# A ten-unit weight ring, spread transposes and a last unit in four pieces, in the expert stage of a fused kernel

### What is the reference?

```python
def _moe2_ref(x, phi, w1, w2):          # x 1536x512, phi 512x32, w1 8x512x1024, w2 8x1024x512
    logits = x @ phi
    d = softmax(logits, axis=0)         # over tokens; cut: max, exp, sum + 1e-9
    slot_input = (d.T @ x).reshape(8, 4, 512)
    for e in range(8):
        h = np.maximum(slot_input[e] @ w1[e], 0.0)
        slot_out[e] = h @ w2[e]
    c = softmax(logits, axis=1)         # over slots
    return c @ slot_out.reshape(32, 512)
```

### What was edited?

The ring has ten buffers; the tenth, `wet`, lies where `xT` was, and unit 9 is sent to it once the logits have been computed from `xT`. The three parts of the transposed combination weights alternate between two banks and stand between units of layer 1; the transpose of the first hidden values comes after unit 4, that of the second after unit 8. The last unit's four transfers signal a semaphore each, and its matmuls go expert by expert, each waiting for its own transfer.

```diff
@@ -76,7 +76,8 @@
     W_LO = (5, 7, 9, 10)
     NEARLY = 4
     NWEB = 2
-    NRING = NEARLY + NCK + NWEB
+    NRING = NEARLY + NCK + NWEB + 1
+    LAST = 4 * NG * 2 - 1
 
     ctx = ExitStack()
     with ctx:
@@ -95,7 +96,13 @@
         coef = sb("coef", [P, 8])
         absb = sb("absb", [P, 2])
         qconst = sb("qconst", [P, 1])
-        x = sb("x", [P, KD, B * S])
+        xs = ExitStack()
+        x = sb("x", [P, KD, B * S], F32, xs)
+        xs.close()
+        hrel = sb("hrel", [P, NG, F2])
+        hT = sb("hT", [P, NG, KF2, P])
+        cT = sb("cT", [3 * SLOTS, NTILE, P], F32R)
+        beside = sb("beside", [P, KD * B * S - NG * F2 - NG * KF2 * P - NTILE * P])
         phi_sb = sb("phi_sb", [P, KD, SLOTS])
 
 
@@ -161,25 +168,20 @@
         dex = sb("dex", [P, TH, NCH, SLOTS])
         cfl = sb("cfl", [P, TH, NCH, SLOTS])
         small = sb("small", [P, 64])
-        rowm = sb("rowm", [1, P])
         rowx = sb("rowx", [1, SLOTS])
         dsum = sb("dsum", [P, P])
         rinv = sb("rinv", [P, 2, SLOTS])
         xts = ExitStack()
         xT = sb("xT", [P, NCH, KD, HALF], F32, xts)
         xts.close()
+        wet = sb("wet", [P, KD * F2])
         c3 = sb("c3", [P, TH, NCH, 3 * SLOTS], F32R)
         siT = sb("siT", [P, KD, E, 32])
         sisb = sb("sisb", [P, DM])
         s3 = sb("s3", [3 * SLOTS, DM], F32R)
-        cT = sb("cT", [3 * SLOTS, NTILE, P], F32R)
-        rest = sb("rest", [P, 1408])
+        so = hrel[:, 0, :].rearrange("p (g n) -> p g n", n=DM)
         cex = lgT[:, :].rearrange("p (t c s) -> p t c s", c=NCH, s=SLOTS)
         ost = wea[:, :, :].rearrange("p r n -> p (r n)")[:, 0:NTILE * DM].rearrange("p (i n) -> p i n", n=DM)
-        x2f = x[:, :, :].rearrange("p k n -> p (k n)")
-        hrel = x2f[:, 0:NG * F2].rearrange("p (g n) -> p g n", n=F2)
-        hT = x2f[:, NG * F2:2 * NG * F2].rearrange("p (g f n) -> p g f n", f=KF2, n=P)
-        so = x2f[:, 2 * NG * F2:2 * NG * F2 + NG * DM].rearrange("p (g n) -> p g n", n=DM)
         srnd = sisb[:, :].bitcast(F32R)
 
 
@@ -228,6 +230,7 @@
         x2_ready, x2_act, x2_dve = sem("x2_ready"), sem("x2_act"), sem("x2_dve")
 
         ew_in = [sem(f"ew_in{i}") for i in range(NRING)]
+        last_in = [sem(f"last_in{j}") for j in range(4)]
         (ew_used, xt_ready, xt_act, xt_dve, lg_ready, lgT_set, pm_set, pmT_ready, rowx_set, lgN_ready, lgN_set, mxb_ready, dsh_set,
          dex_set, si_ready, si_set, dsum_set, den_ready, rinv_step, siT_ready, siT_set, h1_set, hT_ready, hT_set,
          so_set, sf_ready, s3_step, s3_set, c_step, cex_set, c3_set, cT_ready, cT_set, y_ready, y_act, y_dve) = (sem(x_) for x_ in (
@@ -267,7 +270,9 @@
                 return wea[:, b_, :]
             if b_ < NEARLY + NCK:
                 return wec[:, b_ - NEARLY, :]
-            return web[:, b_ - NEARLY - NCK, :]
+            if b_ < NEARLY + NCK + NWEB:
+                return web[:, b_ - NEARLY - NCK, :]
+            return wet[:, :]
 
         def load_ew(sp, L, part=range(4)):
             layer, g, c4 = EW[L]
@@ -278,7 +283,7 @@
                 else:
                     dst = ew_buf(L).rearrange("p (j f n) -> p j f n", j=4, n=DM)[:, j, :, :]
                     src = w2[4 * g + j].rearrange("(c f p) n -> c p f n", c=4, p=P)[c4]
-                sp.dma_start(dst, src).then_inc(ew_in[L % NRING], 16)
+                sp.dma_start(dst, src).then_inc(last_in[j] if L == LAST else ew_in[L % NRING], 16)
 
         q_v = q.rearrange("b h (p t) d -> (b h) p (t d)", p=P)
         k_v = k.rearrange("b h (p t) d -> (b h) p (t d)", p=P)
@@ -311,6 +316,8 @@
         NXB = len(xtbank)
 
         def sync_moe(sp):
+            sp.wait_ge(lg_ready, 1)
+            load_ew(sp, NRING - 1)
             for L in range(NRING, len(EW)):
                 sp.wait_ge(ew_used, L - NRING + 1)
                 load_ew(sp, L)
@@ -376,30 +383,24 @@
             last.then_inc(siT_ready, 1)
             pe.wait_ge(siT_set, 1)
 
-            def combination_transposed():
+            def combination_transposed(i_):
 
                 pe.wait_ge(c3_set, 1)
-                for i_ in range(TH):
-                    if i_ >= 1:
-                        pe.wait_ge(cT_set, i_)
-                    for c in range(NCH):
-                        last = pe.transpose(bank[4][0:96, c * P:(c + 1) * P], c3[:, i_, c, :].bitcast(F32), ident[:, :])
-                    last.then_inc(cT_ready, 1)
-
-            def unit(L):
+                if i_ >= 2:
+                    pe.wait_ge(cT_set, i_ - 1)
+                for c in range(NCH):
+                    last = pe.transpose(bank[5 + i_ % 2][0:96, c * P:(c + 1) * P], c3[:, i_, c, :].bitcast(F32), ident[:, :])
+                last.then_inc(cT_ready, 1)
+
+            def layer1(L):
+                g, c4 = divmod(L, 4)
                 pe.wait_ge(ew_in[L % NRING], 64 * (L // NRING + 1))
-                return ew_buf(L)
-
-            for g in range(NG):
-                for c4 in range(4):
-                    w = unit(4 * g + c4).rearrange("p (j n) -> p j n", j=4)
-                    for n1 in range(N1):
-                        for j in range(4):
-                            last = pe.matmul(H1[g][n1][32 * j:32 * j + 32, :], siT[:, c4, 4 * g + j, :],
-                                             w[:, j, n1 * DM:(n1 + 1) * DM], start=(c4 == 0), stop=(c4 == 3))
-                    last.then_inc(ew_used, 1)
-                if g == 0:
-                    combination_transposed()
+                w = ew_buf(L).rearrange("p (j n) -> p j n", j=4)
+                for n1 in range(N1):
+                    for j in range(4):
+                        last = pe.matmul(H1[g][n1][32 * j:32 * j + 32, :], siT[:, c4, 4 * g + j, :],
+                                         w[:, j, n1 * DM:(n1 + 1) * DM], start=(c4 == 0), stop=(c4 == 3))
+                last.then_inc(ew_used, 1)
 
             def turn(g):
 
@@ -412,19 +413,38 @@
                                             hrel[:, g, (4 * half + f) * P:(4 * half + f + 1) * P], ident[:, :])
                     last.then_inc(hT_ready, 1)
 
-
+            def layer2(L):
+                g, c4 = divmod(L - 4 * NG, 4)
+                if c4 == 0:
+                    pe.wait_ge(hT_set, 2 * (g + 1))
+                if L < LAST:
+                    pe.wait_ge(ew_in[L % NRING], 64 * (L // NRING + 1))
+                w = ew_buf(L).rearrange("p (j f n) -> p j f n", j=4, n=DM)
+                order = [(f, j) for f in range(2) for j in range(4)] if L < LAST else [(f, j) for j in range(4) for f in range(2)]
+                for f, j in order:
+                    if L == LAST and f == 0:
+                        pe.wait_ge(last_in[j], 16)
+                    last = pe.matmul(bank[5 + g][32 * j:32 * j + 32, :], hT[:, g, 2 * c4 + f, 32 * j:32 * j + 32],
+                                     w[:, j, f, :], start=(c4 == 0 and f == 0), stop=(c4 == 3 and f == 1))
+                last.then_inc(ew_used, 1)
+
+            layer1(0)
+            layer1(1)
+            combination_transposed(0)
+            layer1(2)
+            combination_transposed(1)
+            layer1(3)
+            layer1(4)
+            turn(0)
+            layer1(5)
+            combination_transposed(2)
+            layer1(6)
+            layer1(7)
             pe.wait_ge(cT_set, TH)
-            for g in range(NG):
-                turn(g)
-                pe.wait_ge(hT_set, 2 * (g + 1))
-                for c4 in range(4):
-                    L = 4 * NG + 4 * g + c4
-                    w = unit(L).rearrange("p (j f n) -> p j f n", j=4, n=DM)
-                    for f in range(2):
-                        for j in range(4):
-                            last = pe.matmul(bank[5 + g][32 * j:32 * j + 32, :], hT[:, g, 2 * c4 + f, 32 * j:32 * j + 32],
-                                             w[:, j, f, :], start=(c4 == 0 and f == 0), stop=(c4 == 3 and f == 1))
-                    last.then_inc(ew_used, 1)
+            layer2(8)
+            turn(1)
+            for L in range(9, LAST + 1):
+                layer2(L)
             for g in range(NG):
                 pe.wait_ge(so_set, g + 1)
                 last = pe.matmul(bank[7][0:96, :], pick[:, g, :, :], so[:, g, :], start=(g == 0), stop=(g == NG - 1))
@@ -451,14 +471,21 @@
             act.activation(cex[:, :, :, :], cfl[:, :, :, :], ACT.Exp).then_inc(cex_set, 1)
             act.wait_ge(si_ready, 1)
             act.copy(sisb[:, :], bank[5][:, :]).then_inc(si_set, 1)
-            for g in range(NG):
+            def relu(g):
                 act.wait_ge(ew_used, 4 * (g + 1))
                 for n1 in range(N1):
                     act.activation(hrel[:, g, n1 * DM:(n1 + 1) * DM], H1[g][n1][:, :], ACT.Relu).then_inc(h1_set, 1)
-                if g == 0:
-                    for i_ in range(TH):
-                        act.wait_ge(cT_ready, i_ + 1)
```

(12 more changed lines are left out.)

### What does the profiler show before the change?

How to read it: one execution, slowest core, us unless ns; L and a number is a source line. 1 busy time by engine, 2 the same in 40 slices (tenths; PEclk the granted TensorE clock), 3 DMA queues, 4 the chain that set the end, 5 groups by cost and what they waited for, 6 DMA issues and landing times.

```text
span 673.4 us, 8382 instructions
## 1 busy us (share of the span) xinstructions
PE 592.6 (88%) x2885; PEld 389.1 (58%) x2885; DVE 462.8 (69%) x778; ACT 353.2 (52%) x644; POOL 160.8 (24%) x106
## 2 busy tenths in 40 slices
PE   2395999999999998889899999899999999978954
PEld 1143545455555554544688888788888888753311
DVE  4374657575756566646799999999999999852103
ACT  4031565656565565446666666666666666531002
POOL 0020685857575767620000000000000000000000
PEclk9999999999999999989999999999999999999988
DMA  8996949595949292436077777765556755564984
GB/s 183 213 257 164 298 114 281 126 276 131 287 121 281 79 285 70 144 122 253 1 281 281 284 286 291 263 256 189 202 200 230 293 192 188 211 226 169 389 317 187
DMA packets 75882, 145.15 MB, mean 216 GB/s; under 512 B 31968, under 2 KB 42304, under 8 KB 69696
## 3 DMA queue, kind: packets, MB, share of 16 engines
q1 hardware_dynamic: 75840, 144.62, 66.8%
HBM read 101.81 MB, written 19.92 MB: 181 GB/s over the span
## 4 chain that ended last, share of the span: by engine, by line
PE 63%; DVE 19%; ACT 6%; SPq 4%; DMA 4%; issue 3%; DVEq 0%; ACTq 0%
PE bank L693 12%; PE bank L706 12%; PE bank L987 10%; PE bank L973 9%; PE bank L950 7%; DVE pmax L1215 2%; PE bank L398 2%; DVE hd L649 2%; DVE hd L652 2%; DVE gh L646 2%; DVE gl L655 2%; PE bank L906 2%; DVE hw L629 2%; SPq L750 2%; DMA wec<-in_moe_w_dram 2%
## 5 line engine op out<-in xcount | busy, mean ns | idle before, releaser
L1215 DVE TENSOR_REDUCE pmax<-bank 128x1 f32<-128x384 f32 x192 | 102.9, 553 | 76.7 <-PE bank L950 76.0
L1067 ACT ACTIVATE pr<-bank 128x384 f32<-128x384 f32 x192 | 89.9, 489 | 111.1 <-PE bank L973 106.9
L693 PE MATMUL bank<-xhl,wr 128*128 128x512 f32 x576 | 138.3, 389 | 0.1
L693 PEld LDWEIGHTS bank<-xhl,wr 128*128 128x128 f32 x576 | 108.0, 188 | 23.4 <-issue 0.6
L706 PE MATMUL bank<-wr,gh 128*128 128x512 f32 x384 | 118.3, 389 | 0.0
L858 POOL TENSOR_TENSOR psm<-pr,psm 128x768 f32<-128x768 f32 x52 | 94.8, 1824 | 45.9 <-ACT pr L1067 45.9
L973 PE MATMUL bank<-ops 128*128 128x384 f32 x384 | 98.4, 355 | 0.2 <-DMA ops<-mrow 0.2
L950 PE MATMUL bank<-ops 128*128 128x384 f32 x192 | 79.7, 423 | 16.6 <-DVE pmax L1215 6.3
L987 PE MATMUL bank<-pr,vn 128*64 128x384 f32 x384 | 83.5, 513 | 10.2 <-ACT ou L1073 10.2
L706 PEld LDWEIGHTS bank<-wr,gh 128*128 128x128 f32 x384 | 72.1, 188 | 14.9
L973 PEld LDWEIGHTS bank<-ops 128*128 128x128 f32 x384 | 68.3, 192 | 21.0 <-issue 12.6
(11 more groups left out here) (155 smaller groups left out, 653.7 us busy)
## 6 DMA issues: line engine op xcount, KB each, us to landing
wr<-w_kept_dram SPq DMA_DIRECT2D x48, 1024.0 KB, 4.8
w_kept_dram<-wsplit SPq DMA_DIRECT2D x32, 512.0 KB, 4.4
wea<-in_moe_w_dram SPq DMA_DIRECT2D x32, 512.0 KB, 5.8
wec<-in_moe_w_dram SPq DMA_DIRECT2D x24, 512.0 KB, 9.0
ops<-hi SPq DMA_DIRECT2D x48, 192.0 KB, 5.2
wraw<-in_moe_w_in_dram SPq DMA_DIRECT2D x16, 256.0 KB, 5.3
wraw<-in_moe_w_out_dram SPq DMA_DIRECT2D x16, 256.0 KB, 5.5
web<-in_moe_w_dram SPq DMA_DIRECT2D x8, 512.0 KB, 7.4
```

The lines of the kernel that those rows point to most:

```text
L693: last = pe.matmul(hbank[n % HB][:, :], wr[:, n % WR, 0, w_, kd * P:(kd + 1) * P], xhl[:, c, x_, kd, :], start=(i_ == 0), stop=(i_ == len( ...
L1067: act.activation(pr[:, n % PR, head, :], sbank[e % SR][:, 0:HALF], ACT.Exp, scale=SCALE).then_inc(exp_done, 1)
L1215: dve.tensor_reduce(pmax[:, idx // 2, idx % 2:idx % 2 + 1], mbank[n % 2][:, 0:HALF], AX.X, ALU.max).then_inc(mx_taken, 1)
```

### How long did it take before?

| | before |
|---|---|
| time, median of 3 | 671.97 us |
| the profiled execution's own time | 675.22 us |
| its span in the trace | 673.4 us |
| granted TensorE clock, mean | 0.986 |
| TensorE matmul busy | 592.6 us (88%) |
| VectorE busy | 462.8 us (69%) |
| ScalarE busy | 353.2 us (52%) |
| DMA, mean | 216 GB/s |

### What did the forecast say?

Transfers of expert weights were taken to bound the stage. An earlier last landing (5.4 us) plus waiting in pieces (2.55 us) gave 8.0 us off 671.97, so 664.0 us, between 662.5 and 666.5.

### Did it help?

Run time went down by 1.2%.

The changed kernel takes 665.45 us, the median of 6 runs (663.39 to 668.56), against 672.93 us for 6 runs of the kernel before (670.9 to 677.47). The ratio is 0.9883, with a 95% interval of 0.9856 to 0.991; it is faster by 6 to 10 us, about 1.2%. Every ratio here is of the fast executions alone, so it need not be the quotient of two medians.

The account below looks back on a forecast made before the run.

Parts of the forecast that it names:

- the term for the pieces: Last unit: waiting in four pieces leaves a quarter after the last landing, 0.85 of 3.40 us, saving 2.55 us.
- What bounds the stage: Last units of expert weights: transfers bind; TensorE does a unit in 1.92 us but receives one every 5.4 us.
- The rival: Second layer: TensorE's clock stays lower through eight units, 3.4 us each; time about 672.6 us; 0.04 for within 0.3%.
- The tenth buffer: Weight queue: unit 9 goes out at 600.09 into an empty stretch, so the last unit lands 5.4 us earlier.
- the slow rates at the start of the transfers: Weight transfers after 614 us: the slow first slices (287, 318, 357 GB/s) stay.
- The spread transposes: Expert layers: remove some 3 us of TensorE's waits for ScalarE, but bring nothing, TensorE being at least 6 us ahead.

### Why was the prediction right, and where one step of it failed?

Faster by 8.0 us, to 664.0, was forecast; 7.5 us less between the medians was measured (672.93 to 665.45), inside the range of 662.5 to 666.5. Most of it, 5.8 to 6.0 us, comes from sending one 2 MB unit of weights earlier; that the sum came so near is in part luck, since the term for the pieces was worked out wrongly.

**What bounds the stage: right.** The forecast said that transfers of expert weights, not TensorE, decide when the last units (14 and 15) start. TensorE still sat idle for 3.45 us in front of unit 14 after the change. The rival, that TensorE's clock stays low through the whole second layer, did not come: none of its first six units took more than 1.93 us.

**The tenth buffer: right, and the main cause.** It was forecast to save one unit's spacing, 5.4 us, because unit 9 goes out while the queue is empty. With unit 9 sent only after TensorE's first release of a buffer, all else as changed, unit 14 started 37.15 us behind that release in place of 30.62, and the median was 673.74 us beside 674.29 us for the kernel before. Over all profiles, seven units behind the release need 36.3 to 37.2 us and six need 30.6 to 31.2, 5.8 us between the means. The scatter of 0.6 to 0.9 us in each set does not allow 5.4 and 6.0 to be told apart. The forecast also kept the slow rates at the start of the transfers. From 6 to 8 us behind the release they were 331 to 362 GB/s in the three profiles with seven units and 362 to 397 GB/s in the five with six; why they rose stays open.

**The spread transposes: right in the result, not in the margin.** They were said to save TensorE some 3 us and to bring nothing, as it is at least 6 us ahead of the transfers. With the transposes back in their old places it took 37.77 us from the first release to the gathering of the slots, against 37.83. But TensorE then waited only 1.07 us for transfers ahead of unit 14, not 6. In the kernel before, with the same order, it had waited 4.42 us (2.54 and 1.88) up to there; the earlier landings took most of that.

**The pieces: the sum came near, the step failed.** The step was that after the last landing a quarter of the unit is left, hence a quarter of its 3.40 us, 0.85, and that 2.55 us are saved. It took 3.40 us by sixteen and got 0.21 us a record (and 0.11 for a unit of 1.92 us, which is 0.12), but no record runs in 0.21 us. Each of a unit's eight matmuls is two records. A matmul here fills 32 of TensorE's columns, and in the order of the other units four neighbours go to four column groups and run at once: four loads appear in each step of 0.85 us at 1.2 GHz. A piece is one expert, and all of one expert's records go to one column group. Its four records run one behind another, 0.43 us apart at 2.4 GHz, and take 1.83 us from the landing to the gathering, where the whole unit takes 1.86 at that clock. So at equal clock the pieces save next to nothing: 7.21 us from the start of unit 14 to the gathering with them, 7.25 without. When the same 512 KB pieces were cut so that the last two matmuls lie in two column groups, the last one took 0.98 us, in one profile.

The Trainium skill, "TensorE: Matmul & The Clock Gate", part 3 on packing small matmuls, says that matmuls at different tile positions of the array run concurrently. The traces agree: sixteen records in 1.86 us across four groups, four records in 1.83 us within one.

**What the pieces do save goes with the clock.** In the kernel before, the last unit came behind 3.51 us of idleness and ran at 1.2 GHz. In pieces, TensorE begins the last unit early and is hardly idle until its end. In the changed kernel the granted clock fell to 0.50 of full speed during unit 14 and was back at 1.00 when the last piece landed; it did the same with unit 9 sent late and with the pieces alone on the kernel before. With the transposes in their old order it had not fallen at all. In all four profiled kernels with expert-wise pieces the stretch from unit 14 to the gathering is 7.12 to 7.21 us. Waited for whole, the same program took 7.25 us in one profile and 8.99 in another, as the clock fell. With pieces alone added to the kernel before it was 7.14 us against 8.76. The saving is therefore 1.6 to 1.8 us where the last unit would have been at the low level, and nothing where it would not. That the pieces keep the level up is argued, not shown: all five profiles with some kind of pieces had the last piece at 2.4 GHz, and one of the three without had the last unit there. What share of executions is which was not measured. The forecast's 2.55 us for the pieces stands against 1.55 us between the two profiles (8.76 to 7.21), and the tenth buffer's 5.96 between them (36.58 to 30.62) against the forecast's 5.4, so two errors partly cancelled.

### What carries over to other kernels?

Where a stage waits for streamed weights, first ask when its transfers may start: a buffer that lets one more go out in an idle stretch of the queue is worth one unit's spacing, as long as TensorE stays ahead of the transfers (here by 1.07 us in the worse of two orders). Where the last load is cut into pieces, cut it across what runs side by side (column groups here), not along it; a last piece with half the concurrency per byte saves less than its share. Before pricing a part of a group by division, look at whether the group's time by its number is the duration of anything.

### What did the runs show of the hardware?

The granted clock of a stage with short bursts between waits is not the same in two executions of one program. The last unit, waited for whole, came at 2.4 GHz behind 1.86 us of idleness in one profile and at 1.2 GHz behind 2.28 us in another, after a unit 14 that was largely at 1.2 GHz in both (3.54 and 3.13 us). The length of the wait alone does not tell: with unit 9 sent late, a unit behind 3.16 us of idleness ran at 2.4 GHz, the next behind 3.42 us largely at 1.2 GHz, and in the kernel before one behind 2.54 us at 1.2 GHz too (3.51 us).

```profile
642.11 1.92 PE L427 MATMUL bank<-wea,hT 128*32 128x512 f32 x16 [3.16 <-DMA wea<-in_moe_w_dram]
647.45 3.30 PE L427 MATMUL bank<-wea,hT 128*32 128x512 f32 x16 [3.42 <-DMA wea<-in_moe_w_dram]
```

The low level nearly doubles a unit, from 1.92 us to between 3.40 and 3.64 us. At the other end of the stage it also appeared in some executions: layer 1's first two units took 3.64 us in the changed kernel with unit 9 sent late and 5.29 us in the one with its pieces cut the other way, though they are the same instructions there; the granted clock was 1.00 in the one and 0.67 in the other. Comparing from the first release on leaves that out.
